# Expert 0 interleaved with a delta-rule recurrence that works on 64-wide slots

## The diff under test

The attention, the preparation of x and expert 0 become one block. A slot of the recurrence is 64 wide: the two heads of a pair sit in the two partition halves and are multiplied by two matmuls in place of one 128x128 matmul on a block-diagonal operand; the 32x32 blocks of all four partition quarters are transposed by one VectorE instruction; the outputs are formed transposed (48 dimensions by 64 positions), so that x is written to an SBUF tile of 512 tokens by small DMAs, without DRAM and TensorE transposes, and the logits are fp32 matmuls on that tile. All small results go through three PSUM banks used in turn. In step g of the recurrence, expert 0 works on the tile of step g - 1: its eight "make" and eight "use" groups of nine matmuls stand between the recurrence's own products in the order `STEPS`. The sixth tile follows the recurrence. The split x of tiles 0 to 3 and the unscaled results of expert 0 go to DRAM and come back; expert 0's results are multiplied by the shares later, on GpSimd. Experts 1 to 7 and the bilinear stage keep their inner order.

```diff
+STEPS = (("make", 0), ("make", 1), ("make", 2), ("use", 0), ("make", 3), ("use", 1), ("make", 4), ("use", 2),
+         ("make", 5), ("use", 3), ("make", 6), ("use", 4), ("make", 7), ("use", 5), ("use", 6), ("use", 7))
+def place(g):
+    return (g + 2) % TILES
...
+    @block.sync
+        def store_x(g, c):
+            cols = slice(c * B * CHUNK, (c + 1) * B * CHUNK)
+            for n in range(H):
+                at, end = n * D, (n + 1) * D
+                while at < end:
+                    stop = min(end, (at // 128 + 1) * 128)
+                    src = y_turned[(n % 2) * HALF + at - n * D:(n % 2) * HALF + stop - n * D]
+                    sp.dma_start(x_sb[at % 128:at % 128 + stop - at, at // 128, cols].rearrange("q (b t) -> q b t", b=B),
+                                 src.rearrange("q (b j) t -> q j b t", b=B)[:, n // 2]).then_inc(x_loaded, 16)
+                    at = stop
+        def body(g):
+            if g + 1 < GROUPS:
+                sp.wait_ge(made, made_by("KT", g + 1, 3))
+                load_tokens(q_tokens, g + 1)
+            if g >= 2:
+                sp.wait_ge(ye_ready, K * (g - 1))
+                sp.dma_start(y_kept[g - 2], ye[:].rearrange("q k t -> q (k t)")).then_inc(ye_stored, 16)
+            sp.wait_ge(act_out, act_by("Y", g, 1))
+            if g:
+                sp.wait_ge(x_high, K * g)
+                sp.wait_ge(x_low, K * g)
+                sp.wait_ge(made, made_by("LG", g - 1, 0))
+            else:
+                sp.wait_ge(w_low, 2 * FC)
+            store_x(g, 0)
+            if g + 1 < GROUPS:
+                sp.wait_ge(dve_out, dve_by("R", g, 3))
+                load(v_in, g + 1, v_raw, v_loaded)
+            sp.wait_ge(act_out, act_by("Y", g, 3))
+            store_x(g, 1)
+            if g + 2 < GROUPS:
+                sp.wait_ge(made, made_by("U", g, 3))
+                load_k(g + 2)
+                sp.wait_ge(made, made_by("QT", g + 1, 3))
+                load_tokens(k_tokens, g + 2)
+            if g < TILES - 2:
+                sp.wait_ge(x_low, K * (g + 1))
+                sp.dma_start(x_kept[g], x01[:, g % 2].rearrange("q a k t -> q (a k t)").bitcast(F32)).then_inc(x_stored, 16)
...
+    @block.scalar
+        def grams(g):
+            for i in range(4):
+                bank = bank_of("GR", g, i)[:].rearrange("q (s t) -> q s t", s=8)
+                slots = slice(8 * i, 8 * i + 8)
+                for h in range(2):
+                    rows = slice((2 * h + 1) * BLK, (2 * h + 2) * BLK)
+                    act.copy(cross[rows, slots], bank[rows, :, 0:BLK]).then_inc(part_out, 1)
+                for a in range(4):
+                    rows, cols = slice(a * BLK, (a + 1) * BLK), slice(a % 2 * BLK, (a % 2 + 1) * BLK)
+                    act.copy(gram[rows, slots], bank[rows, :, cols]).then_inc(act_out if a == 3 else part_out, 1)
...
+        def x_highs(g):
+            act.wait_ge(x_loaded, X_LOADS * GROUP * (g + 1))
+            if g >= 2:
+                act.wait_ge(g1_done, FC * (g - 1))
+                act.wait_ge(x_stored, 16 * (g - 1))
+            for kk in range(K):
+                act.copy(x01[:, g % 2, 0, kk], x_sb[:, kk]).then_inc(x_high, 1)
...
+        def keep_ye(n):
+            act.wait_ge(g2_done, FC * n + FC + RING)
+            if n:
+                act.wait_ge(ye_stored, 16 * n)
+            for kk in range(K):
+                act.copy(ye[:, kk], banks[2 + kk][:]).then_inc(ye_ready, 1)
...
+    @block.vector
+        def take(g):
+            dve.wait_ge(norm_step, NORM * g + NORM)
+            dve.wait_ge(act_out, act_by("GR", g, 3))
+            dve.transpose(l_prob[:].rearrange("q i j -> q (i j)"), gram[:].rearrange("q p t -> q t p")).then_inc(prob_ready, 1)
+            dve.transpose(b_prob[:], b_hat[:]).then_inc(prob_ready, 1)
+        def give(g):
+            if g:
+                dve.wait_ge(made, made_by("C2", g - 1, 1))
+                dve.wait_ge(t_copied, 4 * g)
+            dve.transpose(d_turned[:].rearrange("q p t -> q t p"), d_prob[:].rearrange("q i j -> q (i j)")).then_inc(inv_ready, 1)
+            dve.transpose(d_natural[:].rearrange("q p s -> q s p"), d_prob[:].rearrange("q i j -> q j i")).then_inc(inv_ready, 1)
+        def body(g):
+            n, work = g - 1, g > 0
+            def low(f):
+                if work:
+                    low_part(n, f)
+            def between(j):
+                if j == 0:
+                    subtract(g, 0)
+                if j == 2:
+                    subtract(g, 1)
+                if j == 5:
+                    low(0)
+                if j == 9:
+                    low(1)
+                if j == 14:
+                    update(g, 0)
+                if j == 15:
+                    update(g, 1)
+                if j == 17:
+                    subtract(g, 2)
+                if j == 18:
+                    subtract(g, 3)
+                if j == 19:
+                    low(2)
+                if j == 25:
+                    low(3)
+                if j == 29:
+                    update(g, 2)
+                if j == 30:
+                    update(g, 3)
+            if g + 1 < GROUPS:
+                invert(g + 1, between)
+                give(g + 1)
+                low(4)
+                if g + 2 < GROUPS:
+                    norms(g + 2, range(4))
+                low(5)
+                if g + 2 < GROUPS:
+                    norms(g + 2, range(4, NORM))
+                low(6)
+                if g + 2 < GROUPS:
+                    take(g + 2)
+                low(7)
+            else:
+                for j in range(BLK - 1):
+                    between(j)
+                for f in range(4, FC - 1):
+                    low(f)
...
+    @block.tensor
-            def products(at, j, par, rhs):
-                out = bank(at, TURN + j)
-                for i in range(4):
-                    mm = pe.matmul(out[:, i * 128:(i + 1) * 128], k_turned[par][:, 4 * j + i], rhs[:, 4 * j + i], start=True, stop=True)
-                mm.then_inc(made, 1)
+        def bank_for(kind, g, i):
+            n = AT[kind, g, i]
+            if n >= 3:
+                last = ORDER[n - 3]
+                if last[0] in BY_DVE:
+                    pe.wait_ge(dve_out, dve_by(*last))
+                else:
+                    pe.wait_ge(act_out, act_by(*last))
+            return banks[5 + n % 3]
+        def products(kind, g, rhs):
+            for i in range(4):
+                out = bank_for(kind, g, i)
+                pe.wait_ge(act_out, act_by("QT" if kind == "GA" else "KT", g, 2 * (i % 2) + 1))
+                for s in range(8):
+                    for h in range(2):
+                        rows, half = slice(h * HALF, h * HALF + D), slice(h * HALF, (h + 1) * HALF)
+                        mm = pe.matmul(out[half, s * CHUNK:(s + 1) * CHUNK], k_turned[rows, g % 2, 8 * i + s], rhs[rows, 8 * i + s],
+                                       start=True, stop=True)
+                mm.then_inc(made, 1)
+        def compose(kind, g):
+            for i in range(2):
+                out = bank_for(kind, g, i)
+                if kind == "C1":
+                    pe.wait_ge(inv_ready, 2 * g + 2)
+                else:
+                    pe.wait_ge(act_out, act_by("C1", g, i))
+                for s in range(PAIRS):
+                    for h in range(2):
+                        upper, lower = slice(2 * h * BLK, (2 * h + 1) * BLK), slice((2 * h + 1) * BLK, (2 * h + 2) * BLK)
+                        slot = PAIRS * i + s
+                        if kind == "C1":
+                            mm = pe.matmul(out[upper, s * BLK:(s + 1) * BLK], cross[lower, slot], d_turned[lower, slot],
+                                           start=True, stop=True)
+                        else:
+                            mm = pe.matmul(out[upper, s * BLK:(s + 1) * BLK], d_natural[upper, slot], cross[upper, slot],
+                                           start=True, stop=True)
+                mm.then_inc(made, 1)
+        def by_pair(out, width, i, *terms):
+            for p in range(8):
+                for n, (lhs, rhs, depth, rows_out) in enumerate(terms):
+                    for h in range(2):
+                        rows = slice(h * HALF, h * HALF + depth)
+                        mm = pe.matmul(out[h * HALF:h * HALF + rows_out, p * width:(p + 1) * width], lhs(rows, p), rhs(rows, p),
+                                       start=(n == 0), stop=(n == len(terms) - 1))
+            return mm
...
+        def outputs(g, c):
+            pe.wait_ge(masked, GROUP * g + c + 1)
+            for i in (2 * c, 2 * c + 1):
+                out, slot, pair = bank_for("Y", g, i), c * PAIRS + 8 * (i % 2), 8 * (i % 2)
+                pe.wait_ge(act_out, act_by("T", g, i))
+                by_pair(out, CHUNK, i,
+                        (lambda rows, p: state[rows, pair + p], lambda rows, p: q_turned[rows, slot + p], D, D),
```

(250 more changed lines are left out.)

1330 lines of the change are left out of this document (565 added, 765 removed).

## The program it belongs to

```python
# q, k, v: (4, 8, 768, 48), beta: (4, 8, 768)
k_n = k / (norm(k) + 1e-6)
for t in range(768):                              # the recurrence, per batch and head
    y[t] = q[t] @ state                           # state: 48 x 48
    v_old = state^T k_n[t]
    state += beta[t] * outer(k_n[t], v[t] - v_old)
x = y as (3072, 384)
logits = x @ w_gate                               # (3072, 8)
P = exp(logits - max); 8 times: rows to sum 1, columns to sum 1, times N / E
out = sum over e of P[:, e] * (relu(x @ w1[e]) @ w2[e])      # 8 experts, hidden 1024
result = (((out @ v1) * (out @ v2)) @ v3) @ v_out            # hidden 1024; v3 @ v_out is formed first
```

## The kernel as it stood

| | before |
|---|---|
| time, median of three | 2384.89 us |
| the profiled execution | 2387.98 us |
| its span | 2386.3 us |
| TensorE busy | 2292.4 us, 96% |
| VectorE busy | 775.0 us, 32% |
| ScalarE busy | 558.1 us, 23% |
| GpSimd busy | 514.7 us, 22% |
| moved by DMA | 88.89 MB |

### Its profile

The page is one execution under the profiler, slowest core; times in us unless marked ns, Lnnn a source line. Parts: engine busy times, 40 slices in busy tenths (PEclk is TensorE's granted clock), DMA queues, the critical chain, the costliest instruction groups (busy, mean ns, idle before and its releaser), DMA issues.

```text
span 2386.3 us, 38280 instructions
## 1 busy us (share of the span) xinstructions
PE 2292.4 (96%) x14262; PEld 1943.2 (81%) x14262; DVE 775.0 (32%) x1352; ACT 558.1 (23%) x1037; POOL 514.7 (22%) x407
## 2 busy tenths in 40 slices
PE   7998989889999999999999999999999999999996
PEld 5797988777888888888888888888888888788885
DVE  5787877452222222222222222222222221311111
ACT  3443443411121121121112112112111211322221
POOL 3222212111031131022113113113112210522321
PEclk9988989999999999999999999999999999999998
DMA  9655533301020020001001002001000100100000
GB/s 177 93 82 82 82 55 81 94 3 48 5 62 9 9 62 5 8 27 43 9 7 59 9 9 62 9 9 43 22 9 14 56 9 4 53 14 13 13 19 21
DMA packets 235518, 88.89 MB, mean 37 GB/s; under 512 B 180144, under 2 KB 228272, under 8 KB 235440
## 3 DMA queue, kind: packets, MB, share of 16 engines
q1 hardware_dynamic: 235440, 87.79, 16.7%
HBM read 76.66 MB, written 11.11 MB: 37 GB/s over the span
## 4 chain that ended last, share of the span: by engine, by line
PE 77%; DVE 1%; issue 1%; DMA 0%; SPq 0%; POOL 0%; ACT 0%; DVEq 0%; ACTq 0%; POOLq 0%
PE mbank L1093 32%; PE mbank L1107 32%; PE mbank L1264 8%; PE mbank L1279 4%; DVE sums L1031 0%; DVE x_lo L1226 0%; DMA early<-p_rows 0%; POOL early L951 0%; DMA stage<-v3o 0%; DMA p_rows<-by_token 0%; DVE early L1015 0%; DVE h_lo L1006 0%; SPq L905 0%; SPq L909 0%; DVE x_hi L1229 0%
## 5 line engine op out<-in xcount | busy, mean ns | idle before, releaser
L1006 DVE SCALAR_TENSOR_TENSOR h_lo<-mbank,h_hi 128x512 fp32r<-128x512 f32 x384 | 265.4, 691 | 963.8 <-ACT h_hi L980 963.7
L980 ACT ACTIVATE h_hi<-mbank 128x512 fp32r<-128x512 f32 x384 | 229.5, 598 | 1266.0 <-PE mbank L1093 1266.0
L1093 PE MATMUL mbank<-x_hi,w_hi 128*128 x1152 | 450.7, 391 | 12.0 <-DVE h_lo L1006 10.6
L1093 PE MATMUL mbank<-x_lo,w_hi 128*128 x1152 | 450.3, 391 | 0.0
L1093 PE MATMUL mbank<-x_hi,w_lo 128*128 x1152 | 450.3, 391 | 0.0
L1107 PE MATMUL mbank<-h_hi,w_lo 128*128 128x512 f32 x1152 | 448.6, 389 | 0.0
L1107 PE MATMUL mbank<-h_hi,w_hi 128*128 128x512 f32 x1152 | 448.6, 389 | 0.0
L1107 PE MATMUL mbank<-h_lo,w_hi 128*128 128x512 f32 x1152 | 448.3, 389 | 0.0
L951 POOL TENSOR_TENSOR early<-early 128x512 f32 (+1 forms) x144 | 182.5, 1298 | 1119.9 <-DVE early L1015 1093.7
L1093 PEld LDWEIGHTS mbank<-x_hi,w_hi 128*128 128x128 f32 x1152 | 217.4, 189 | 58.4 <-issue 13.4
L1093 PEld LDWEIGHTS mbank<-x_lo,w_hi 128*128 128x128 f32 x1152 | 217.6, 189 | 45.4
(11 more groups left out here) (158 smaller groups left out, 2178.5 us busy)
## 6 DMA issues: line engine op xcount, KB each, us to landing
stage<-in_moe_w_dram SPq DMA_DIRECT2D x128, 192.0 KB, 2.6
early<-p_rows SPq DMA_DIRECT2D x48, 256.0 KB, 3.3
k_pad<-in_k_dram SPq DMA_DIRECT2D x12, 384.0 KB, 6.5
k_raw<-in_k_dram SPq DMA_DIRECT2D x24, 192.0 KB, 5.0
q_pad<-in_q_dram SPq DMA_DIRECT2D x12, 384.0 KB, 7.1
v_raw<-in_v_dram SPq DMA_DIRECT2D x24, 192.0 KB, 4.6
x_rows<-y SPq DMA_DIRECT2D x96, 48.0 KB, 2.1
early<-x_rows SPq DMA_DIRECT2D x6, 768.0 KB, 6.2
```

The source lines that it names most:

```text
L980: act.activation(h_hi[:, f % RING], banks[f % 2][:], ACT.Relu).then_inc(high_h, 1)
L1006: dve.scalar_tensor_tensor(h_lo[:, f % RING], banks[f % 2][:], 0.0, h_hi[:, f % RING].bitcast(F32), ALU.max, ALU.subtract).then_inc(low_h, 1)
L1093: mm = pe.matmul(banks[f % 2][:], w[:, f, rows], x[:, k, tile], start=first, stop=(k == K - 1 and x is xl))
```

## Measured

Run time went up by 0.58%.

The kernel takes 2399.80 us (median of four runs, 2397.68 to 2400.96), beside 2385.97 us before. The ratio is 1.0058, with a 95% interval of 1.0043 to 1.0073: about 14 us slower, where 110 us less had been forecast.

What follows compares the result with a forecast made beforehand. TensorE was taken to bound every stage touched: start 88, steps 447, sixth tile 33, maximum, exponentials and late reloads 12, seven experts 1370, last stage 325, together 2275 us, range 2235 to 2330.

Steps and rivals of the forecast that it cites:

- the sixth tile of expert 0: After the recurrence: expert 0's last tile, the only one not moved into the recurrence, takes 33 us.
- the maximum, the exponentials and late reloads: Between the sixth tile and the seven experts: 12 us added for these three together.
- The step that seven experts and the last stage carry over unchanged: After the Sinkhorn stage: seven experts take 1370 us and the last stage 325 us.
- The mechanism of the recurrence: Recurrence: TensorE is the busy engine, so almost none of expert 0's five tiles hides; steps sum to 447 us.
- the start: Ahead of the recurrence: 88 us, against 80 before, with expert 0's weights added.
- the spared work: Recurrence: 64-wide slots cut a step's TensorE work from 55 to about 48 us.
- one transpose for four: Recurrence, VectorE: four quarter transposes of 1.98 us become one, paying for eight more operations; VectorE stays behind TensorE.
- The product sets: Recurrence: two 64x48 matmuls per slot, 73 ns each, bring both sets together from 16.4 to about 10 us.
- Single steps: Recurrence: 81 us of TensorE work with a tile, 85 with waits; summed as 52 + 3 x 85 + 78 + 62.
- Three banks in turn, small copies and scattered x stores: Recurrence: 4 us of waits per step for three rotating banks; copies and stores were feared only in the slower case.
- the rival of 110 us per step: Recurrence: waits make the five loaded steps 110 us instead of 85, ending at 2400 us; chance of slower 0.05.
- the step without a tile: Recurrence: the first of the six steps, with no expert tile beside it, takes 52 us.

## Review

### Why the prediction was wrong

The forecast was 2275 us, 110 less than before; measured were 2400, 14 more. Two things made the outcome: TensorE stood in wait of GpSimd while the Sinkhorn rounds ran, and the matmuls of the experts, which nothing had changed, came at a longer pitch. The forecast was a sum over stages, and its terms can be held against the trace.

**The main cause, a term mis-sized by 63 us: what GpSimd does between the column sums.** The forecast gave the sixth tile of expert 0 33 us and 12 us more for the maximum, the exponentials and late reloads, and counted expert 1's first tile at full rate. That is 78 us for two tiles, which took 140.9. In the change, each of the first six sums over partitions stands between splits of expert 1's weights, and the seventh behind the last of them. (A split forms the low part of a weight.) GpSimd stood idle 6 to 7 us at nearly every change between the two kinds of operation, VectorE waited for the sum with the tile's own work behind it, and TensorE stood 59 us in open gaps and ran the stretch at a granted clock of 0.78. The forecast put GpSimd's order in this stage at nothing; before, that engine was busy 22% of the span and had 0% of the chain of work that ended last. With the same work in three groups, and nothing else changed, the kernel took 2355 us, 45 us less, and the two tiles 93.8 us. So 47 of the 63 us are shown to come from this order. The other 16 are of the same making as far as the trace tells: two gaps of 10 us were left, one behind a column sum, one behind a weight that was loaded late because GpSimd freed a buffer late; no run took them away. The trace before had shown the cheap case (sums in a row, 3 to 5 us apart where nothing else held them), and the change had taken it away.

**The step that seven experts and the last stage carry over unchanged (1370 and 325 us).** For the experts it failed by 44 us: the 41 tiles behind the Sinkhorn stage took 1381 us, where 1337 had been given. The matmuls of 512 columns of the steady experts are issued every 226.67 ns before and every 233.33 ns after (the mean distance of their starts), both at a granted clock of 1.00 (2.4 GHz). The code of those stages is nearly the same; what moved is the tensors. Before, weights and moving operands all start 128 bytes above a multiple of 512. After, four small tensors between them (2592 bytes, 32 more than five times 512) leave the moving operands 32 bytes off the weights. With 480 unused bytes put in to take the distance back to zero, the kernel took 2351 us, 49 us less, at 226.67 ns. With the weights of the kernel before put 32 bytes off, that kernel took 2434 us, 47 us more, at 233.33 ns. Shifting all of it by 32 bytes left the pitch alone. Each of the two causes by itself turns the sign: with the sums grouped alone the change gains 1.3%, with the distance closed alone 1.5%, and with the grouping and 32 bytes of padding it took 2320 us, 2.5% less than before.

**The mechanism of the recurrence was right, its size partly by luck.** The forecast said that expert 0 does not hide behind the recurrence but adds its full TensorE time, and that narrower slots give some back. Both came out: in the five steps with a tile TensorE was busy 346 of 352 us, and the six steps took 430 us, 262 without the five tiles (5 x 33.6 us), where they had taken 325 before. The forecast had 447 us. But it had read the old steps as 60 us each, and they were 54 (see the start below), so it gave the spared work 76 us where it was 63. What one transpose for four is worth in time no run shows; VectorE was busy 183 of those 352 us, in which TensorE stood idle for 6. The product sets fell, and further than from 16.4 to about 10 us for both; here is one set, 128 records, in 3.95 us where it was 8.2:

```profile
306.04 3.95 PE L752 MATMUL bank<-q_turned,k_turned 48*64 48x64 f32 x128
```

Single steps were 75.7, 78.2, 74.6, 67.9 and 55.3 us with a tile, where 85, 85, 85, 78 and 62 had been given. Three banks in turn, small copies and scattered x stores did not hold them up; the rival of 110 us per step fell. Only the step without a tile was longer than thought, 78 us in place of 52, with TensorE busy 53 us at a granted clock of 0.69. Its longest waits in the trace are 8.4 us for the keys' DMA and 8.9 us in three parts for VectorE's subtraction; no run took them away.

**The start was misread by 30 us.** The forecast took the recurrence to begin at 80 us, so that it would at 88. The first residual product stands at 114.7 us before and 118.0 us after; queries, keys and compositions of the first steps lie ahead of it. The same work was then missing from the 360 us read as six steps, so that start and recurrence together were off by only 13 us.

The errors are 30 us for the start, -17 for the recurrence, 63 for the two tiles, 44 for the 41 others and 1 for the last stage: 121 us, which leads from 2275 to the profiled span of 2396. The range ended at 2330 us, 55 above the forecast: it had room for the 44 us alone, but not for the 63, and not for both. What would have shown the first is a list, engine by engine, of what the new program order puts beside what; what would have shown the second is a look at where the allocator puts the operands.

### What to carry to other kernels

Work that is moved next to an unlike operation on an engine can cost more than the work: here it was 6 to 7 us for each change around splits of 1 us. So on GpSimd keep partition reductions in a row and tensor operations in a row, above all where a chain of rounds waits for them. When a kernel is rebuilt, compare the issue pitch of matmuls that did not change, at equal granted clock, and if it differs, compare the start addresses of weights and moving operands. A stage that was out of the sum because nothing in it changed is still worth one row after the fact.

### What the runs showed of the hardware

- **fp32r matmuls of 128x128 by 512 columns, back to back, have a mean pitch that depends on where the tensors lie.** At a granted clock of 1.00 it was 226.67, 228.9 or 233.33 ns, the same in every part of some 1300 us of an execution; single distances were 226 to 227 ns in the kernel before and 230 to 235 ns in the kernel after. It was 226.67 ns in all three profiles where weights and moving operands started at the same remainder to 512 bytes (128 or 160), and 233.33 ns in all three where they lay 32 bytes apart. At 64 bytes apart one profiled execution had 233.33 and one 228.9 ns, and the times of both such kernels lie at two levels some 25 us apart. (The 5904 matmuls of the 41 tiles at 4.4 ns more are 26 us.) Which granule counts, and why one kernel can have two pitches, no run tells apart.
- **A change between a partition reduction and a subtraction of two tensors on GpSimd left it idle 6 to 7 us in most cases, up to 11 us, in both directions;** like operations follow in 1 us (splits) and 3.2 to 3.9 us (sums with VectorE's part between them). Between a reduction and a memset the trace before shows no such gap (0 us in front of the memset, 1.5 us behind it), though the memset's own record takes 7.9 us and may hide one.
- **TensorE's gaps cost more than their length:** the stretch with 59 us of open gaps had a granted clock of 0.78, so part of the matmuls between them ran at 1.2 GHz, and those right behind a gap have a recorded duration of 0.8 in place of 0.4 us. TensorE was busy 81.6 us with work that takes 67.2 us at full clock.
